# A first tile fed in halves, first results moved from SBUF to SBUF, and another order on VectorE

**Trace summary.** The page is one execution under the profiler, slowest core; times in us unless marked ns, Lnnn a source line. Parts: engine busy times, 40 slices in busy tenths (PEclk is TensorE's granted clock), DMA queues, the critical chain, the costliest instruction groups (busy, mean ns, idle before and its releaser), DMA issues.

```text
span 909.9 us, 22364 instructions
## 1 busy us (share of the span) xinstructions
PE 848.4 (93%) x9952; PEld 710.3 (78%) x9952; DVE 433.0 (48%) x604; ACT 318.2 (35%) x522; POOL 182.1 (20%) x143
## 2 busy tenths in 40 slices
PE   3275999999999999999999999999999999999998
PEld 3274877787778777877888887888888888888887
DVE  6966979827961697169711112213232233323332
ACT  3321543354335433543454346642121211212111
POOL 1192322132223122223222314420000000000000
PEclk7565999999999999999999999999999999999999
DMA  9446015513451244125412137012020202010011
GB/s 291 149 121 172 16 55 150 167 44 89 115 155 39 80 132 138 56 79 132 137 59 75 42 121 262 1 31 74 1 70 1 70 1 70 1 30 6 3 34 35
DMA packets 51664, 75.11 MB, mean 83 GB/s; under 512 B 5616, under 2 KB 33136, under 8 KB 51184
## 3 DMA queue, kind: packets, MB, share of 16 engines
q1 hardware_dynamic: 48224, 72.01, 26.8%
q10 hardware_dynamic: 3344, 1.67, 0.7%
HBM read 54.79 MB, written 18.87 MB: 81 GB/s over the span
## 4 chain that ended last, share of the span: by engine, by line
PE 85%; DVE 8%; issue 2%; DMA 2%; ACT 1%; POOL 1%; SPq 0%; ACTq 0%; POOLq 0%; DVEq 0%
PE att L990 46%; PE acc L990 26%; PE hid L990 12%; DVE gb L735 2%; POOL act_lo L502 1%; DMA w_raw<-in_w 1%; DVE bv L895 1%; DMA qb<-in_k_t 1%; ACT act_hi L523 0%; DVE gb L733 0%; DVE gb L768 0%; DMA ka<-in_k_t 0%; ACT am L523 0%; DVE rw L843 0%; DVE rw L832 0%
## 5 line engine op out<-in xcount | busy, mean ns | idle before, releaser
L502 POOL TENSOR_TENSOR act_lo<-act,act_hi 128x512 fp32r<-128x512 f32 x96 | 131.8, 1374 | 386.0 <-ACT act_hi L523 386.0
L523 ACT ACTIVATE act_hi<-act 128x512 fp32r<-128x512 f32 x126 | 79.5, 631 | 222.2 <-DVE act L976 118.5
L976 DVE TENSOR_TENSOR act<-att,act 128x512 f32<-128x512 f32 x72 | 49.8, 692 | 177.9 <-PE att L990 177.9
L990 PE MATMUL acc<-act_hi,w_out_hi 128*128 128x512 f32 x288 | 117.2, 407 | 1.5 <-POOL act_lo L502 0.8
L990 PE MATMUL acc<-act_lo,w_out_hi 128*128 128x512 f32 x288 | 112.5, 391 | 0.0
L990 PE MATMUL acc<-act_hi,w_out_lo 128*128 128x512 f32 x288 | 112.5, 391 | 0.0
L990 PEld LDWEIGHTS acc<-act_hi,w_out_hi 128*128 128x128 f32 x288 | 54.0, 187 | 16.7 <-POOL act_lo L502 4.5
L990 PE MATMUL att<-x_hi,w_in_hi 128*128 128x512 f32 x144 | 58.8, 408 | 6.9 <-DMA x_lo<-x_lo_scratch 6.9
L990 PE MATMUL att<-x_hi,w_lo 128*128 128x512 f32 x162 | 63.3, 391 | 0.0
L990 PE MATMUL att<-x_lo,w_hi 128*128 128x512 f32 x162 | 63.3, 391 | 0.0
L990 PE MATMUL att<-w_in_hi,w_lo 128*128 128x512 f32 x162 | 63.3, 391 | 0.0
(11 more groups left out here) (141 smaller groups left out, 1505.9 us busy)
## 6 DMA issues: line engine op xcount, KB each, us to landing
kb<-in_k_t SPq DMA_DIRECT2D x24, 192.0 KB, 3.5
qb<-in_q_t SPq DMA_DIRECT2D x24, 192.0 KB, 3.4
bv<-in_v_tok SPq DMA_DIRECT2D x12, 384.0 KB, 3.1
kn<-in_k_tok SPq DMA_DIRECT2D x12, 384.0 KB, 3.4
x_hi_scratch<-y_hi SPq DMA_DIRECT2D x48, 96.0 KB, 2.7
x_scratch<-x_out SPq DMA_DIRECT2D x6, 768.0 KB, 3.6
out<-x_out SPq DMA_DIRECT2D x47, 96.0 KB, 2.2
ka<-in_k_t SPq DMA_DIRECT2D x22, 192.0 KB, 3.4
```

The costliest lines, as they stand in the source:

```text
L502: nc.gpsimd.tensor_tensor(act_lo[:, i % 2, :], act[:, i % 2, :], act_hi[:, i % 2, :].bitcast(F32), ALU.subtract).then_inc(gl_set, 1)
L523: return nc.scalar.activation(dst, src, ACT.Copy, scale=scale)
L976: nc.vector.tensor_tensor(a, hid2[(3 * i + j) % 4][:, :], a, ALU.max).then_inc(max_set, 1)
L990: return nc.tensor.matmul(dst, lhsT, rhs, start=start, stop=stop)
```

**Old kernel.**

| | before |
|---|---|
| time, median of 3 runs (lowest to highest) | 912.18 us (911.42 to 914.59) |
| time of the profiled execution / its span | 911.73 / 909.9 us |
| TensorE (PE) busy | 848.4 us, 93% |
| weight loads (PEld) busy | 710.3 us, 78% |
| VectorE (DVE) busy | 433.0 us, 48% |
| ScalarE (ACT) busy | 318.2 us, 35% |
| GpSimd (POOL) busy | 182.1 us, 20% |
| mean granted TensorE clock, share of full | 0.962 |

**Task.**

```python
# attention, per batch and head, over t
k_n = k / (norm(k) + 1e-6)
y[t] = q[t] @ state
state = state + beta[t] * outer(k_n[t], v[t] - k_n[t] @ state)
x = y.transpose(0, 2, 1, 3).reshape(3072, 384)
x = square(relu(x @ w_in)) @ w_out            # w_in 384 x 2048, w_out 2048 x 384
x = max(relu(x @ w1), x @ w2, x @ w3) @ w_out2  # 384 x 768 each, 768 x 384
```

**Modification.**

- PSUM is one tensor of 4 banks twice, so that VectorE can read the key products of round 1 straight from banks 4 to 7; K2 and K3 (the key products of round 1) and Q0 stand before X0 in `plan`.
- The first tile is fed in halves of 256 tokens: 64 feed steps of 256 columns in place of 32 of 512, P three steps behind H in place of two. The first half needs only Y0. Q1, R1, V1, Y1 and S1 are merged into the first 19 feed steps, the chain of round 1 into the later ones.
- The model's rows are dealt to partitions anew: a head's 32 last rows lie in partitions 96 to 127. So Y of steps 0 and 1 is copied from `y_hi`, `y_lo` (SBUF) straight to `x_hi`, `x_lo` (SBUF) in 3 pieces per 48 rows in place of one to DRAM and a load back. All stores of Y have 3 pieces now, and `w_in` is loaded in the same order of rows.
- The low parts of `w_out` are made one 128-row block at a time, one behind each H of the first half.
- The constants by which VectorE's order is worked out are others; for r = 0 ScalarE takes both copies behind T0.

The diff, cut to its core:

```diff
         four = ctx.enter_context(nc.psum_tensor("att", [P, 4, 512], F32))
         att = [four[:, i, :] for i in range(3)]
-        hid = [four[:, 3, :], ctx.enter_context(nc.psum_tensor("hid", [P, 512], F32))[:, :]]
-        acc = [ctx.enter_context(nc.psum_tensor(f"acc{i}", [P, 512], F32)) for i in range(3)]
+        next_four = ctx.enter_context(nc.psum_tensor("acc", [P, 4, 512], F32))
+        hid = [four[:, 3, :], next_four[:, 0, :]]
...
+        HALF_T = TT_ // 2
+        N0 = 2 * NF
+        def step0(t):
+            return NF * (t + 1) if t else 0
+        def tile_of(i):
+            return max(i // NF - 1, 0)
+        def cols_of(i):
+            return slice(HALF_T * (i // NF), HALF_T * (i // NF + 1)) if i < N0 else slice(0, TT_)
+        def in_bank(bank, i):
+            return bank[:, 0:HALF_T] if i < N0 else bank[:, :]
+        def slot(buf, i):
+            return buf[:, i % 4 // 2, HALF_T * (i % 2):HALF_T * (i % 2 + 1)] if i < N0 else buf[:, i % 2, :]
+        def users(i):
+            return max(i - 3, 0) if i < N0 else i - 1
+        def at_once(i):
+            return i < N0 or i % NF < 2
+        def two_on(i):
+            return i >= N0 and i % NF + 2 < NF
+        WIDE = 2 * D
+        REST = P - WIDE
+        def head_pieces(buf, y, e, g, cols):
+            x = (e + g) % 2
+            rows = y[CK * e:CK * e + D, g].bitcast(F32).rearrange("d (n b) t -> d n (b t)", b=NB)
+            yield buf[D * x:D * x + D, 0:KM, cols], rows[:, 0:KM, :]
+            at = D * x
+            while at < D * x + D:
+                k, p = at // REST, at % REST
+                count = min(REST - p, D * x + D - at)
+                yield buf[WIDE + p:WIDE + p + count, k, cols], rows[at - D * x:at - D * x + count, KM, :]
+                at += count
...
             more = r + 1 < NR
             if r:
                 out = [("X", r), ("T", r)]
-                out += [("K", 2 * r + 2), ("K", 2 * r + 3), ("root", r + 1)] if more else []
+                out += [("K", 2 * r + 2), ("K", 2 * r + 3)] if more else []
                 if r == 1:
                     out[1], out[2] = out[2], out[1]
                 for s in (2 * r, 2 * r + 1):
                     out += [("R", s), ("V", s), ("Q", s)] if s % 2 == 0 else [("Q", s), ("R", s), ("V", s)]
                     out += [("Y", s), ("S", s)]
-                return out
-            return [("X", 0), ("lo", 0), ("lo", 1), ("lo", 2), ("T", 0), ("mask", 0), ("K", 2), ("V", 0), ("K", 3), ("Y", 0),
-                    ("S", 0), ("Q", 1), ("R", 1), ("V", 1), ("root", 1), ("Y", 1), ("norm", 1), ("S", 1)]
+                return out[:-8] + [("root", r + 1)] * more + out[-8:]
+            return [("X", 0), ("lo", 0), ("lo", 1), ("lo", 2), ("T", 0), ("V", 0), ("root", 1), ("Y", 0), ("S", 0)]
+        def chain_end():
+            return [("Q", 1), ("R", 1), ("V", 1), ("Y", 1), ("S", 1)]
         def feed(t):
-            out = []
-            for f in range(NF + 2):
-                out += [("H", NF * t + f)] if f < NF else []
-                out += [("P", NF * t + f - 2)] if f >= 2 else []
+            out, n, lag = [], NF if t else N0, 2 if t else 3
+            for f in range(n + lag):
+                out += [("H", step0(t) + f)] if f < n else []
+                out += [("P", step0(t) + f - lag)] if f >= lag else []
             return out
         ON_PE = ("K", "X", "T", "Q", "R", "V", "S", "Y")
...
                     at += 1
             return out + work[at:]
-        plan = [("K", 0), ("K", 1), ("root", 0), ("norm", 0), ("Q", 0)] + chain(0) + [("x", 0)]
+        EARLY, SWITCH = 0, 19
+        plan = [("K", 0), ("K", 1), ("root", 0), ("norm", 0), ("K", 2), ("Q", 0), ("K", 3)] + chain(0)
+        plan += [("part", f) for f in range(EARLY)] + [("x", 0)]
         for t in range(NR):
             steps = feed(t)
-            if t + 1 < NR:
-                begin, end = (10, 27) if t == 0 else (2, 27)
-                steps = merged(steps, chain(t + 1), begin, end) + [("x", t + 1)]
+            if t == 0:
+                first, rest = steps[:SWITCH], steps[SWITCH:]
+                steps = merged(first, chain_end(), 2, 17) + merged(rest, chain(1), 0, len(rest) - 9) + [("x", 1)]
+                for f in range(EARLY, NF):
+                    steps.insert(steps.index(("H", f - EARLY)) + 1, ("part", f))
+            elif t + 1 < NR:
+                steps = merged(steps, chain(t + 1), 4 if t == 1 else 2, 27) + [("x", t + 1)]
             if t + 1 == NR:
                 for n in range(NW2):
...
+        BANKS, BEFORE, last_in = {}, {}, {}
+        BANKS["K", 0], BANKS["K", 1] = (0, 1), (2, 3)
+        BANKS["K", 2], BANKS["K", 3] = (4, 5), (6, 7)
+        for point in ("X", "T", "V", "Y"):
+            BANKS[point, 0] = (0, 1)
+        BANKS["Q", 0] = BANKS["S", 0] = (2, 3)
+        ring = [w for w in plan if w[0] in ON_PE and w not in BANKS]
         for i, w in enumerate(ring):
-            BANKS[w] = (att[2 * i % 3], att[(2 * i + 1) % 3])
-            BEFORE[w] = (ring[i - 2] if i >= 2 else None, ring[i - 1] if i >= 1 else None)
-        BANKS["K", 2] = BANKS["K", 3] = (acc[0], acc[1])
-        BANKS["Q", 0] = (hid[1], acc[2])
-        BANKS["S", 0] = BANKS["S", 1] = (hid[0], hid[1])
-        BANKS["K", 0], BANKS["K", 1] = (att[0], att[1]), (att[2], hid[0])
+            BANKS[w] = (2 * i % 3, (2 * i + 1) % 3)
+        for w in [w for w in plan if w[0] in ON_PE]:
+            BEFORE[w] = tuple(last_in.get(b) for b in BANKS[w])
+            for half, b in enumerate(BANKS[w]):
+                last_in[b] = (w, half)
+            BANKS[w] = tuple((att + [hid[0], hid[1]] + acc)[b] for b in BANKS[w])
...
                         flush(i // 2, ("ttt", 2))
                         pe = max(pe, ve)
-                    pe += 2.5 if w == ("X", 0) else us[what] * (2 if i < 2 and what not in "HP" else 1)
+                    scale = 0.55 if what in "HP" and i < N0 else 2 if opening and what in "TVYSQ" else 1
+                    pe += 2.5 if w == ("X", 0) else us[what] * scale
+                if w == ("x", 0):
+                    pe, opening = max(pe, 70.5), False
                 if what == "root":
                     flush(i, ("gather", 2))
-                    todo += [("norm", i, 0, 2.2)] * (i > 1) + inverse_work(i)
-                    free["norm" if i > 1 else "inv", i, 0] = max(pe, ve) + 1.0
+                    todo += [("norm", i, 0, 2.2)] * (i > 0) + inverse_work(i)
...
@@ -371,23 +434,25 @@
             def y_store(s):
                 at = s // 2 * TT_ + s % 2 * NG * P
                 for g in range(NG):
-                    for src, dst, done in ((y_hi, yh_v, yh_set), (y_lo, yl_v, yl_set))[:1 if s < 2 else 2]:
+                    for src, dst, done in ((y_hi, xh_v, yh_set), (y_lo, xl_v, yl_set)):
                         sp.wait_ge(done, 2 * s + g + 1)
                         for e in range(2):
-                            rows = slice(CK * e, CK * e + D)
-                            sp.dma_start(dst[(e + g) % 2][:, :, at + P * g:at + P * g + P],
-                                         src[rows, g].bitcast(F32).rearrange("d (n b) t -> d n (b t)", b=NB)
-                                         ).then_inc(st_y if s > 1 else st_y0_hi[g], 16)
+                            for to, part in head_pieces(dst, src, e, g, slice(at + P * g, at + P * g + P)):
+                                sp.dma_start(to, part).then_inc(st_y, 16)
             def x_first(j):
                 for g in range(NG):
-                    sp.wait_ge(st_y0_hi[g], N_ST // 4 * (j + 1))
-                    cols = slice(P * (NG * j + g), P * (NG * j + g + 1))
-                    sp.dma_start(x_hi[:, :, cols].bitcast(F32), xh_v[:, :, cols]).then_inc(ld_x0, 16)
+                    for src, buf, done in ((y_hi, x_hi, yh_set), (y_lo, x_lo, yl_set))[:2 if j else 1]:
+                        sp.wait_ge(done, 2 * j + g + 1)
+                        cols = slice(P * (NG * j + g), P * (NG * j + g + 1))
+                        for e in range(2):
+                            for to, part in head_pieces(buf, src, e, g, cols):
+                                sp.dma_start(to.bitcast(F32), part).then_inc(ld_x0[j], 16)
             def x_load(t):
                 sp.wait_ge(st_y, N_ST * 2 * t)
-                sp.wait_ge(h_p, NF * t)
+                sp.wait_ge(h_p, step0(t))
                 cols = slice(t * TT_, t * TT_ + TT_)
                 for k in range(KM):
...
                         qb_load(i + 2)
-                    y_store(i)
                     if i < 2:
                         x_first(i)
+                    else:
+                        y_store(i)
+                    if i == 0:
+                        sp.wait_ge(ld_x0[0], N_ST)
                     if i == 1:
-                        sp.wait_ge(ld_x0, 128)
                         qb_load(2)
                         qb_load(3)
...
-                        to, a, b = lo[:, part, :], raw[:, part, :], hi[:, part, :]
```

(209 more changed lines are left out.)

36 lines of the change are left out of this document (12 added, 24 removed).

**After the run.** The edit cost 3.5% of the run time.

The changed kernel is slower: 944.06 us (median of 4 runs, 943.36 to 944.45) against 911.9 us for the kernel before (median of 4 runs, one more than above), a ratio of 1.0347 with a 95% interval of 1.0332 to 1.0362. The profiled execution took 943.36 us, its span is 941.5 us, 31.6 us longer than before.

What follows compares the result with a forecast made beforehand. TensorE, nearly always busy once feeding starts, was taken as the bound. An 18 us earlier start, less 7.5 us for moved phases and 4 us for halving, saves 6.5 us: 906 us, 8 times in 10 between 899 and 912.

Steps and rivals of the forecast that it cites:

- TensorE is nearly always busy: From the first feed step at 86.19 us on; the end moves with feeding's start and TensorE's work after it.
- twelve such issues in the opening: Before the first H, on ScalarE's queue: twelve issues at 0.48 us, 6 us, then one landing of 3.24 us.
- The sum: Whole kernel: 18 us gained at the start, less 7.5 us and 4 us given back, 6.5 us saved.
- some 18 us earlier: Opening: the first H comes at about 68 us in place of 86.19 us.
- K2, K3 and Q0 cost nothing any more: Opening: these phases are free, since TensorE idles during the first inverse.
- the forecast's steps: After T0 at 49.67 us: spread 2, V0 2.0, copies 1, Y0 2.0, high/low copies 2, issues 6, landing 3.24 us.
- Halving: First tile: 121 ns per 256-column matmul if the weight load hides; 288 pairs, 14 ns dearer each, cost 4 us.
- The 7.5 us for the phases moved behind the start: Q1, R1, V1, Y1, S1 between feed steps: four of 1.08 us, Y1 near 2 us, next steps 2.27 for 2.04.
- the two terms' 11.5 us: Time given back after the start: 7.5 us for the moved phases and 4 us for the halved matmuls.
- should not wait: Round 1's first inverse starts earlier as well, so X1 should not wait; no size given.
- The way to a slower kernel that was named: Halved matmuls: weight load unhidden or GpSimd lagging; 150 ns each costs 17 us, about 919 us; slower: 0.11.

**Why the prediction was wrong.**

The main cause: in every round after the first, each attention step now issues 24 stores of its results Y in place of 8, all on SyncE's queue and most at 0.47 us each. After a round's last Y that is 12.3 to 13.3 us, and the load of the next tile waits for the last of them to land. TensorE stood 26.2 us at the five tile boundaries, and worked at half clock behind each stop. With the stores alone put back to 8 (and the loads fitted to them) the changed kernel took 910.8 us in place of 944.1; with the 24 stores alone put into the kernel before, that took 953.4 us in place of 912.2. With all 24 kept but each round's last Y some 8 us earlier, the stops shrank from 26.2 to 0.6 us and the time to 920.7 us.

Point by point:

- **"TensorE is nearly always busy, so the end moves with two things: when feeding starts, and how much work TensorE has after that"**. This is the step that failed. It was true of the kernel before, and it was carried over to the changed one without asking what its 93% rested on. The diff said that all stores of Y have 3 pieces. The prediction priced twelve such issues in the opening, at 0.48 us a piece, and put nothing for the 24 behind the last Y of every later round, which by the same price are 11.5 us. The last Y comes 13.7 to 16.6 us ahead of the tile's end, and the landing of the stores and the loads themselves have to follow. In the kernel before, the loads needed first landed only 1.7 to 3.2 us ahead of that end.
- **The clock.** The sum has no term for it, so it takes full speed after the start. Behind each boundary's stop there was a stretch at 1.2 GHz: at the first the granted clock averaged 0.58 over the 5.1 us after it. With 8 stores in place of 24, TensorE's busy time fell from 862.6 to 853.6 us for the same matmuls, and net all of it from tile 1 on. Behind the five boundaries TensorE had worked 22.9 us at a granted clock of 0.50, against 3.2 us then. So the half clock cost some 9 us beside 23.4 us of waiting.
- **The first H "some 18 us earlier".** It came 14.0 us earlier in the changed kernel and 11.8 with the stores put back. The step that failed is "K2, K3 and Q0 cost nothing any more: TensorE idles during the first inverse". K3 (key products of round 1) got its keys only at 41.9 us, since their load stood behind the loads of `w_out`, in which the queue stuck for 15 us, and then took 11 us to land. K3 and the 20 filling matmuls behind it then kept TensorE from X0, the first product after the inverse, until 47.5 us in place of 43.2. These 4.3 us are nearly the whole miss: V0 started at 56.4 us, where the forecast's steps add up to 51.7, and from V0 to the first H it took 15.8 us where they add up to 16.2. Within these 15.8 us two terms were off and cancelled: the twelve direct copies took about 0.65 us each to issue in place of 0.48, but the last landed in 1.8 us in place of 3.2.
- **Halving: "121 ns for 256, if the weight load hides behind it".** Right. Nine half matmuls took 1.08 us, 120 ns each. The Trainium skill's page "TensorE: Matmul & The Clock Gate", section "Back-to-back issue gap", gives N/2.4 + 2.5 ns as the gap of an isolated matmul, an estimate of 109 ns for 256 columns. It adds that in a stream of weight loads and matmuls both set the spacing; the trace of such a stream shows 120.
- **The 7.5 us for the phases moved behind the start** were right as far as can be seen: a half step behind a phase took 1.27 in place of 1.08 us, and a phase of 64 matmuls 1.08 us. But tile 0 grew by more than the two terms' 11.5 us. With 8 stores a step it took 109.9 us in place of 94.4, 15.5 us more: 13.3 us of busy time and 2.2 us of waiting. The forecast had that X1, the first product of round 1's inverse, "should not wait"; it waited 2.3 us for VectorE's `tx`, and the granted clock was 0.50 for some 3 us behind that wait. A stop of 1.4 us at the tile's end was new too.
- **The sum without the stores.** 6.5 us of gain were forecast; with the stores put back the difference is 1.4 us (912.2 to 910.8), and the ratio's interval, 0.997 to 1.001, includes no change at all. By the starts of the tiles that kernel gains 11.8 us in the opening, loses 15.5 us in tile 0, gains 3.1 us in tiles 1 to 4 and loses 0.3 us behind them; the two profiled spans differ by 0.9 us. The 3.1 us had no term in the forecast: TensorE's idle time in these four tiles is 2.1 us in place of 8.4, and its waits for VectorE's `bv`, 3.7 us before, are gone, while its busy time is 3.2 us longer. VectorE's new order and the later place of the next round's inverse may be the cause; no run changed them alone.
- **The rivals.** The way to a slower kernel that was named, an unhidden weight load or a GpSimd that can't keep up with the halves, did not occur: the halved matmuls took 120 ns, and in tile 0 no wait for GpSimd stands among TensorE's. Its time has a slip besides: 906 us and 17 us more are 923 us, not 919. The result came by a way that was not among them.

**What to carry to other kernels.**

When a change cuts one transfer into several, count the issues on their queue at every place where the helper is called, and ask at each which load waits for the last of them; one that hides in the opening may not hide in the loop. A TensorE at 93% says only that its inputs arrive in time today: the slack ahead of each handover is the figure to write down first (here 1.7 to 3.2 us between the landing of the first loads and the tile's end, against 7.5 us of further issues). If a layout has to be dealt out anew, do it on the side with slack or with fewer transfers: with 8 loads in place of 6 the kernel was level with the one before, while 24 stores in place of 8 cost 33 us. Giving part of the stores to another engine's queue was not tried. And a phase that moves into idle time is free only if its inputs are there: look where its load stands in the queue.

**What the runs showed of the hardware that was not expected.**

- In the changed kernel stops of 6.6, 4.7, 6.2 and 5.2 us each had a stretch of nearly 7 us with a granted clock of 0.50 beside them (186.4 to 193.1 us at the first), and the fifth, 2.6 us in three parts, one of some 3 us. With 8 stores a step the first boundary's stop of 1.4 us was followed by one too, 0.50 from 185.9 to 189.1 us, while at the other boundaries, with 1.0 us of waiting between them, the clock stayed at 1.00. So a short wait can cost more than its own length.
- Issuing a copy from SBUF to SBUF mostly took 0.59 to 0.65 us, a store to DRAM or a load from it mostly 0.43 us. The last copy on the path landed in 1.8 us (medians by size 1.8 to 2.4 us), the store and load in a row of the kernel before in 3.2 us each.
- SyncE's queue stood 11.3 and 4.0 us in single issues of the `w_out` loads while the DMA engines were busy (their mean share is 0.9 in the first slice). A load placed behind bulk loads in program order is late even if nothing it needs is late. What exactly holds the queue there, no run isolated.
